# Attention, routed experts and gated MLP on one core: the routing steps of VectorE, the token matmuls and the first gathers in another order

## The diff under test

On TensorE, down product 0 goes to bank 7 and is cut in three: the token matmuls stand behind its fourth chunk and write into bank 6, and the transposes of block 1's h behind its sixth. On VectorE the factor steps stand ahead of `split_x(1)`, the steps to the lanes ahead of those to the tables, each half of `split_h(1)` stands by itself, and `y_copy(0)` behind `split_x(2)`. The register loads from the table stand behind `split_h(1)`. On ScalarE `split_h(1)` and `split_gv(0, 32)` stand ahead of the wait for the table, and the second half of h waits until down product 0 is done. GpSimd gathers block 2 ahead of the factors of the star.

```diff
--- before.py
+++ after.py
@@ -698,16 +698,16 @@
                 split_star_w2(kk)
 
             pool.sem_inc(y_free, 1)
+            for i in range(2):
+                pool.wait_ge(x_stored[i], 16 * (NT // 2))
             pool.wait_ge(f_stored, 32)
+            gather(2)
             for i in range(PEEL):
                 pool.indirect_dma_start(out=f_star[:, i, :], out_offset=None, in_=f_dram,
                                         in_offset=bass.IndirectOffsetOnAxis(ap=star_idx[:, i:i + 1], axis=0))\
                     .then_inc(f_gathered, 16)
-            for i in range(2):
-                pool.wait_ge(x_stored[i], 16 * (NT // 2))
             pool.wait_ge(table_ready, 1)
             blocks = pool.value_load(table[0:1, T_NB:T_NB + 1], min_val=NT, max_val=NBLK)
-            gather(2)
             gather(3)
             pool.wait_ge(rows_ready, 1)
             store(0)
@@ -866,11 +866,16 @@
             split_x(1)
             split_h(0)
             relu(1)
+            act.wait_ge(h_turned, 2)
+            for half in range(2):
+                if half:
+
+                    act.wait_ge(y_made, 1)
+                copy(h_hi[:, 4 * half:4 * half + 4, :], bank[3 + half][:, :].rearrange("p (k c) -> p k c", c=P)).then_inc(h_hi_ready, 1)
+            split_gv(0, 32)
             act.wait_ge(table_ready, 1)
             blocks = act.value_load(table[0:1, T_NB:T_NB + 1], min_val=NT, max_val=NBLK)
             next_kth = act.value_load(table[0:1, T_KTH + 2:T_KTH + 3], min_val=0, max_val=E - 1)
-            split_h(1)
-            split_gv(0, 32)
             split_x(2)
             with act.If(next_kth > 0):
                 split_w1(next_kth)
@@ -1196,7 +1201,7 @@
                                         ident[:, :])
                 last.then_inc(h_turned, 1)
 
-            def down(i, kth, chunks=range(KF)):
+            def down(i, kth, chunks=range(KF), b=5):
                 for kk in chunks:
                     if kk % 4 == 0:
                         pe.wait_ge(h_lo_ready[kk // 4], i + 1)
@@ -1204,9 +1209,9 @@
                         pe.wait_ge(w2_split, KF // 2 * kth + kk // 2 + 1)
                     hi = w2_hi[:, bass.ds(kth % 2, 1), kk, :]
                     lo = w2_lo[:, bass.ds(kth % 2, 1), kk, :]
-                    pe.matmul(bank[5][:, :], h_hi[:, kk, :], hi, start=(kk == 0), stop=False)
-                    pe.matmul(bank[5][:, :], h_hi[:, kk, :], lo, start=False, stop=False)
-                    last = pe.matmul(bank[5][:, :], h_lo[:, kk, :], hi, start=False, stop=(kk == KF - 1))
+                    pe.matmul(bank[b][:, :], h_hi[:, kk, :], hi, start=(kk == 0), stop=False)
+                    pe.matmul(bank[b][:, :], h_hi[:, kk, :], lo, start=False, stop=False)
+                    last = pe.matmul(bank[b][:, :], h_lo[:, kk, :], hi, start=False, stop=(kk == KF - 1))
                     if kk == KF - 1:
                         last.then_inc(y_made, 1)
 
@@ -1220,7 +1225,7 @@
             def tokens():
                 pe.wait_ge(hot_ready, 3)
                 for t in range(NT):
-                    last = pe.matmul(bank[7][:, 0:2 * NSLOT], lane_hot[:, t, :], block_val[:, t, :, :].rearrange("p a b -> p (a b)"),
+                    last = pe.matmul(bank[6][:, P:P + 2 * NSLOT], lane_hot[:, t, :], block_val[:, t, :, :].rearrange("p a b -> p (a b)"),
                                      start=(t == 0), stop=(t == NT - 1))
                 last.then_inc(token_done, 1)
 
@@ -1234,9 +1239,11 @@
             rank()
             turn_h(0)
             up(1, 0)
-            down(0, 0)
+            down(0, 0, range(0, 4), 7)
             tokens()
+            down(0, 0, range(4, 6), 7)
             turn_h(1)
+            down(0, 0, range(6, KF), 7)
             down(1, 0, range(0, KF // 2))
             pe.wait_ge(table_ready, 1)
             blocks = pe.value_load(table[0:1, T_NB:T_NB + 1], min_val=NT, max_val=NBLK)
@@ -1555,18 +1562,18 @@
             tile(NT - 1, 1, 8 * (NT - 2), last=2)
             x_star_copy(1)
 
-            def split_h(i):
-                for half in range(2):
+            def split_h(i, halves=(0, 1)):
+                for half in halves:
                     rows = slice(4 * half, 4 * half + 4)
                     dve.wait_ge(h_hi_ready, 2 * i + half + 1)
                     dve.tensor_tensor(h_lo[:, rows, :], bank[3 + half][:, :].rearrange("p (k c) -> p k c", c=P),
                                       h_hi[:, rows, :].bitcast(F32), ALU.subtract).then_inc(h_lo_ready[half], 1)
 
-            def y_copy(i):
+            def y_copy(i, b=5):
                 dve.wait_ge(y_made, i + 1)
 
                 dve.wait_ge(y_free, i + 1)
-                dve.tensor_scalar(y_cur[:, :], bank[5][:, :], fac[:, bass.ds(i, 1)], None, ALU.mult).then_inc(y_ready, 1)
+                dve.tensor_scalar(y_cur[:, :], bank[b][:, :], fac[:, bass.ds(i, 1)], None, ALU.mult).then_inc(y_ready, 1)
 
             dve.wait_ge(logit_ready, NT)
             first_best(TB).then_inc(onehot_ready, 1)
@@ -1577,7 +1584,6 @@
             dve.tensor_tensor(picked[:, later, :], out_l[:, later, :], onehot[:, later, :], ALU.mult).then_inc(dif_ready, 1)
             dve.wait_ge(dif_ready, 1)
             dve.tensor_reduce(fsum[:, 0, :], picked[:, :, :], AX.X, ALU.add).then_inc(sel_ready, 1)
-            split_x(1)
             dve.wait_ge(f_zeroed, 16)
             dve.wait_ge(gate_exp, 1)
             step(dve.tensor_reduce(fsum[:, 2, :], ex[:, :, :], AX.X, ALU.add))
@@ -1587,6 +1593,7 @@
                                           op0=ALU.add, op1=ALU.mult))
             dve.reciprocal(factor[:, :, :], bc(fsum[:, 3, :], XW - DM)).then_inc(factor_ready, 1)
 
+            split_x(1)
             dve.wait_ge(rank_done, 1)
             step(dve.tensor_tensor(over[:, :, :], bc(bank[6][:, NT * E:(NT + 1) * E], NT), bc_mid(iota_full[:, :], E), ALU.is_gt))
             step(dve.tensor_reduce(nblk[:, :], over[:, :, :], AX.X, ALU.add))
@@ -1598,54 +1605,52 @@
             step(dve.tensor_reduce(cum_blk, r_ee[0][:, :, :], AX.X, ALU.add),
                  dve.tensor_tensor(r_ee[1][:, :, :], upto[:, :, :], bc_mid(used, E), ALU.mult))
             split_h(0)
-            step(dve.tensor_tensor(base[:, :], cum_blk, nblk[:, :], ALU.subtract),
-                 dve.tensor_reduce(cum_used[:, :], r_ee[1][:, :, :], AX.X, ALU.add))
+            step(dve.tensor_tensor(base[:, :], cum_blk, nblk[:, :], ALU.subtract))
             step(dve.scalar_tensor_tensor(out=r_rank[:, :, :], in0=bc_mid(base[:, :], NT), scalar=float(P),
                                           in1=bank[6][:, 0:NT * E].rearrange("p (t e) -> p t e", e=E),
-                                          op0=ALU.mult, op1=ALU.add),
-                 dve.tensor_tensor(le_blk[:, :, :], bc_mid(cum_blk9[0:1, :], NSLOT), bc(iota_p[0:1, 0:NSLOT], C), ALU.is_le))
+                                          op0=ALU.mult, op1=ALU.add))
             step(dve.tensor_tensor(r_cand, r_rank[:, :, :], onehot[:, :, :], ALU.mult),
-                 dve.tensor_tensor(le_used[:, :, :], le_blk[:, :, :], bc_mid(used9[0:1, :], NSLOT), ALU.mult))
-            step(dve.tensor_reduce(slot[:, :], slot_part[:, :, :], AX.X, ALU.add),
-                 dve.tensor_reduce(table_f[:, T_KTH:T_KTH + NSLOT], le_used[:, :, :], AX.X, ALU.add))
-            step(dve.tensor_copy(slot_i[:, 0, :], slot[:, :]),
-                 dve.tensor_tensor(le_k[:, :, :], bc_mid(cum_used[0:1, :], E), bc(iota_p[0:1, 0:E], E), ALU.is_le))
+                 dve.tensor_reduce(cum_used[:, :], r_ee[1][:, :, :], AX.X, ALU.add))
+            step(dve.tensor_reduce(slot[:, :], slot_part[:, :, :], AX.X, ALU.add))
+            step(dve.tensor_copy(slot_i[:, 0, :], slot[:, :]))
             step(dve.tensor_scalar(slot_i[:, 1, :], slot_i[:, 0, :], 7, None, ALU.logical_shift_right),
                  dve.tensor_scalar(slot_i[:, 2, :], slot_i[:, 0, :], P - 1, None, ALU.bitwise_and))
-
-            step(dve.tensor_copy(slot_f[:, :, :], slot_i[:, 1:3, :]),
...
-            step(dve.tensor_scalar(table_f[:, T_EXP:T_EXP + E], table_f[:, T_EXP:T_EXP + E], float(E - 1), None, ALU.min))
-            dve.tensor_copy(table[:, 0:T_NB + 1], table_f[:, 0:T_NB + 1]).then_inc(table_ready, 1)
+            step(dve.tensor_copy(slot_f[:, :, :], slot_i[:, 1:3, :]))
             dve.tensor_tensor(lane_hot[:, :, :], bc(slot_f[:, 1, :], P), bc_mid(iota_p[:, :], NT), ALU.is_equal)\
                 .then_inc(hot_ready, 1)
             step(dve.tensor_tensor(block_hot[:, :, :], bc(slot_f[:, 0, :], NSLOT), bc_mid(iota_p[:, 0:NSLOT], NT), ALU.is_equal))
             dve.tensor_scalar(block_val[:, :, 0, :], block_hot[:, :, :], iota_me[:, 0:1], None, ALU.mult).then_inc(hot_ready, 1)
             dve.tensor_tensor(block_val[:, :, 1, :], block_hot[:, :, :], bc(iota_t[:, :], NSLOT), ALU.mult).then_inc(hot_ready, 1)
 
-            dve.wait_ge(table_ready, 1)
-            blocks = dve.value_load(table[0:1, T_NB:T_NB + 1], min_val=NT, max_val=NBLK)
```

(37 more changed lines are left out.)

## What the kernel has to compute

```python
def reference(q, k, v, moe_*, moe2_*):
    x = attention(q, k, v)                     # local window and block sums, 1536 x 512
    # routed experts: N=1536 tokens, D=512, E=8 experts, F=1024
    logits = x @ w_gate
    e_idx = argmax(logits, axis=1)
    gate_w = softmax(logits)[arange(N), e_idx]
    eom = 1 / (1 + exp(-(x @ w_output_gate)))
    for e in range(E):
        mask = e_idx == e
        h = maximum(x[mask] @ w1[e], 0)
        out[mask] = gate_w[mask] * eom[mask, e] * (h @ w2[e])
    # gated MLP, 512 -> 1536 -> 512
    return (sigmoid(out @ w_gate2) * (out @ w_val2)) @ w_out2
```

## Where the time went without the edit

| what | us |
|---|---|
| median of three runs | 611.09 |
| lowest and highest run | 609.93, 612.68 |
| the profiled execution's own time | 609.7 |
| its span in the profile | 608.1 |
| TensorE (PE) busy | 580.0 (95%) |
| VectorE (DVE) busy | 304.4 (50%) |
| ScalarE (ACT) busy | 245.0 (40%) |
| GpSimd (POOL) busy | 97.5 (16%) |

### Profiler output for the unedited kernel

The page is one execution under the profiler, slowest core; times in us unless marked ns, Lnnn a source line. Parts: engine busy times, 40 slices in busy tenths (PEclk is TensorE's granted clock), DMA queues, the critical chain, the costliest instruction groups (busy, mean ns, idle before and its releaser), DMA issues.

```text
span 608.1 us, 9679 instructions
## 1 busy us (share of the span) xinstructions
PE 580.0 (95%) x3060; PEld 493.9 (81%) x3061; DVE 304.4 (50%) x719; ACT 245.0 (40%) x546; POOL 97.5 (16%) x142
## 2 busy tenths in 40 slices
PE   5898999889799999999999999999999999999995
PEld 4798899788678888888888888888888888888884
DVE  7566678867746326432364343544344544333431
ACT  4666666522254226222333333443333434333321
POOL 5530500981211111111000000002000002000002
PEclk9999999889999999999999999999999999999998
DMA  9795337411564511351143333235333235333201
GB/s 258 170 253 148 86 113 259 163 58 8 166 217 168 194 36 52 104 194 48 36 138 105 103 104 91 67 102 174 104 105 86 86 88 169 108 103 93 80 1 70
DMA packets 100175, 71.54 MB, mean 118 GB/s; under 512 B 36144, under 2 KB 85296, under 8 KB 100144
## 3 DMA queue, kind: packets, MB, share of 16 engines
q1 hardware_dynamic: 96880, 60.59, 33.8%
q0 software_dynamic: 3264, 10.56, 5.1%
HBM read 61.31 MB, written 9.82 MB: 117 GB/s over the span
## 4 chain that ended last, share of the span: by engine, by line
PE 85%; DVE 8%; ACT 3%; issue 1%; DMA 1%; POOL 0%; POOLq 0%; SPq 0%; DVEq 0%; ACTq 0%
PE bank L1291 11%; PE bank L1293 11%; PE bank L1292 11%; PE bank L1302 5%; PE bank L1304 5%; PE bank L1303 5%; PE bank L1001 4%; PE bank L1207 4%; PE bank L1209 3%; PE bank L1208 3%; PE bank L1186 3%; PE bank L1188 3%; PE bank L1187 3%; PE bank L1009 2%; PE bank L1195 1%; PE bank L1036 1%
## 5 line engine op out<-in xcount | busy, mean ns | idle before, releaser
L1729 DVE TENSOR_TENSOR hid<-bank,sig 128x512 f32<-128x512 f32 x36 | 24.9, 692 | 137.9 <-PE bank L1293 137.9
L762 ACT ACTIVATE probs<-probs,neg_max 128x184 f32<-128x184 f32 x96 | 42.2, 440 | 39.4 <-DVE neg_max L1414 39.0
L723 POOL DMA_INDIRECT out_dram<-o_sb,out_idx x12 | 11.7, 976 | 287.0 <-ACT o_sb L729 284.2
L1291 PE MATMUL bank<-x_hi,w_hi_g 128*128 128x512 f32 x144 | 56.6, 393 | 0.0
L1293 PE MATMUL bank<-x_hi,w_lo_g 128*128 128x512 f32 x144 | 56.1, 390 | 0.0
L1304 PE MATMUL bank<-w_hi_o,hid_lo 128*128 128x512 f32 x144 | 56.1, 390 | 0.0
L1291 PE MATMUL bank<-x_hi,w_hi_v 128*128 128x512 f32 x144 | 56.1, 390 | 0.0
L1292 PE MATMUL bank<-x_lo,w_hi_g 128*128 128x512 f32 x144 | 56.1, 390 | 0.0
L1292 PE MATMUL bank<-x_lo,w_hi_v 128*128 128x512 f32 x144 | 56.1, 390 | 0.0
L1302 PE MATMUL bank<-w_hi_o,hid_hi 128*128 128x512 f32 x144 | 56.1, 390 | 0.0
L1303 PE MATMUL bank<-w_lo_o,hid_hi 128*128 128x512 f32 x144 | 56.1, 390 | 0.0
(11 more groups left out here) (259 smaller groups left out, 1224.7 us busy)
## 6 DMA issues: line engine op xcount, KB each, us to landing
stage_g<-in_moe_w_gate_dram SPq DMA_DIRECT2D x36, 256.0 KB, 3.1
stage_v<-in_moe_w_val_dram SPq DMA_DIRECT2D x36, 256.0 KB, 3.6
stage_o<-in_moe_w_out_dram SPq DMA_DIRECT2D x36, 256.0 KB, 2.6
w_raw<-in_moe_w_dram SPq DMA_DIRECT2D x4, 1024.0 KB, 6.1
w_raw<-in_moe_w_dram SPq DMA_DIRECT2D x2, 2048.0 KB, 11.5
y_tokens<-y_cur POOLq DMA_DIRECT2D x13, 256.0 KB, 2.3
q_in<-in_q_dram SPq DMA_DIRECT2D x12, 256.0 KB, 3.1
k_raw<-in_k_dram SPq DMA_DIRECT2D x16, 192.0 KB, 3.6
```

The lines of the kernel that those rows point to most:

```text
L1291: pe.matmul(bank[w][:, :], w_hi[u][w][:, cols], x2_hi[:, tg, kk, :], start=(kk == 0), stop=False)
```

## Expected

TensorE, busy 95% of the span, was taken to bound the kernel. VectorE's terms, 1.4 + 0.9 - 1.3 - 0.3 - 0.8, sum near 0, so the second hole takes back the first's gain: 610.8 us, range 609.0 to 612.4.

## Measured

The kernel now needs 0.51% more time.

| what | before | after |
|---|---|---|
| median, us (19 runs each) | 609.46 | 613.28 |
| lowest and highest, us | 607.99, 612.68 | 610.78, 614.78 |
| ratio to before, 95% interval | | 1.0051 [1.0034, 1.0067] |
| the profiled execution's own time, us | 609.7 | 614.78 |
| its span, us | 608.1 | 613.2 |

The kernel is slower, by 0.51% or about 3.1 us. As a shift, then, it said 0.3 us less, at most 1.3 us more, and 3.1 us more was measured. The profiled execution of after is the slowest of its 19 runs, and its attention, which the change doesn't touch, ended 1.4 us later than in the profile before.

A forecast was written before the change was run, and what follows sets the result against it.

The forecast's parts named there:

- TensorE's first hole: Down product 1 waits 1.65 us for h_lo; about 1.4 us of this was to go.
- the second hole: Transposes of block 2's tokens wait 1.80 us for x_cur, held by VectorE's queue; TensorE's wait was to become about 3.2 us.
- the wait ahead of xe_lo filled: On VectorE, the factor steps fill about 1.4 us of its 1.74 us wait ahead of xe_lo.
- y_cur taken out: On VectorE, y_cur with its small copy, about 0.9 us, goes out from ahead of x_cur.
- The wait for the first half of h_hi: VectorE must now wait about 1.3 us for the first half of h_hi.
- the two register loads: VectorE's two loads from the table, once hidden, stand open behind the last h_lo, costing 0.8 us.
- the table steps running alone: On VectorE, the table steps run nearly alone after the h_hi wait, costing some 0.3 us more.
- What the first hole gives, the second takes back: x_cur lands where it did, about 161.4; TensorE, done earlier, waits about 3.2 us, so the 1.4 us gain is lost.
- The strongest way to the other side: VectorE's loads and waits cost little, x_cur comes 2.5 to 3 us earlier, about 608.0 us; faster by over 0.5%: chance 0.14.

The follow-up runs named there:

- the first experiments: Four variants: x_cur early, wait filled, and register loads later against the kernel after; x_cur late against the kernel before. Ratios to before 0.9978, 1.0022, 1.0012 and 1.0079.

## Afterwards

### Why the kernel became slower, and where the prediction went wrong

The kernel became slower by 0.51%, about 3.1 us. The main cause is that VectorE's queue brings block 2's tokens (their copy, x_cur) 0.8 us later, so that TensorE, now done 1.45 us earlier with the work in front of it, waits for them for 4.06 us in one piece, and that around the end of such a wait its clock falls to half. In the profiled execution the twelve matmuls behind the wait took 0.43 us each instead of 0.23 us (granted clock 0.50 instead of 1.00), and the way from block 2's transposes to block 3's took 11.47 us instead of 8.71. Nearly the same wait, 4.00 us, in a kernel that differed only in the order of the gathers cost 1.58 us there (10.29 against 8.71 us). So 0.8 us of delay and 1.6 to 2.8 us of clock bracket the measured 3.1 us. Over all runs the mean granted clock has a median of 0.986 after (19 runs) and 0.991 before (31 runs, taken with the first experiments); 0.005 of 612 us, an estimate, is again about 3 us of work. That the clock is a cost of its own is shown two ways. With fourteen matmuls that nobody reads in the wait, x_cur as late as ever, the clock stayed at 1.00 and the kernel went from 1.0051 [1.0034, 1.0067] to 1.0022 [1.0007, 1.0038] of the time before. With the old order and x_cur alone delayed, a wait of 3.94 us brought the clock down, and the kernel took 1.0079 [1.0053, 1.0106], where the delay alone would have given 1.0036. The Trainium skill, "TensorE: Matmul & The Clock Gate", section "What's actually happening", says that an idle array is gated from 2.4 to 1.2 GHz and needs sustained work to come back. The traces agree: the granted clock after was 0.90 in the wait, 0.50 behind it and 1.00 later.

Point by point:

- The prediction said that TensorE's first hole, the 1.65 us that down product 1 waits for h_lo, closes by about 1.4 us: right. Down product 1 started 1.45 us earlier into the stage (14.66 against 16.11 us) and the wait for h_lo went.
- It said that the second hole, the 1.80 us that the transposes of block 2's tokens wait for x_cur, is made by VectorE's queue and not by the gather: right. With the gather sent 3.9 us later into the stage the ratio was 1.0052, as with it early.
- It added up when VectorE reaches x_cur, and came out near 0 (no later, no earlier): this missed by 0.8 us. The terms that brought time were right: 1.36 us of the wait ahead of xe_lo filled, 0.87 us of y_cur taken out. Those that cost it were too small. The wait for the first half of h_hi was 1.69 us, not 1.3; the two register loads stood open for 0.99 us, not 0.8; the wait for the token matmuls grew from 0.84 to 0.99 us, which was not in the sum. What remains for the table steps running alone is 0.21 us, near the 0.3 taken. The sum is 1.36 + 0.87 - 1.69 - 0.99 - 0.15 - 0.21 = -0.8 us, and TensorE's wait 4.06 us instead of 3.2.
- "What the first hole gives, the second takes back" is the step that failed. It priced a wait of TensorE by its length alone. Two short waits (1.65 and 1.80 us), behind both of which the clock stays at 1.00, were merged into one of 4.06 us, and the clock behind it, 1.6 to 2.8 us, was not in the sum at all. The range, 609.0 to 612.4, left no room for it. Whether the clock would also have fallen behind the 3.2 us that were forecast was not run: behind 2.98 us it held in one trace, behind 2.92 us in another it fell. So whether a right sum for x_cur would have saved the forecast stays open.
- The strongest way to the other side was x_cur 2.5 to 3 us earlier and a gain of about 3 us. It was partly there to be had. With x_cur's copies put right behind the last h_lo TensorE had no wait for them and no half clock there, and the ratio was 0.9978 [0.9954, 1.0001]. In that trace TensorE then waited 2.92 us for block 4, whose gather stands in GpSimd's queue behind the store of block 0, and that store took 7.3 us to land. With y_cur of block 0 earlier as well that wait was 0.78 us, but the time was 0.9989 [0.9972, 1.0006], so how much of the median this store costs stays open.

The place of the register loads matters. With them alone moved behind xe_lo of block 2 the wait fell to 2.98 us, the clock held in the profiled execution, and the kernel took 1.0012 [0.9988, 1.0036]. The Trainium skill, "DMA: Bandwidth & Descriptors", section "Latency and other measured facts", gives a `tensor_load` a floor of about 600 ns. If each of the two register loads is one, that would be 1.2 us, an estimate; here the two together left VectorE without an instruction for 0.99 us, and the measurement decides.

### What to carry to other kernels

Price a wait of TensorE by its length and by what the clock does behind it: here two holes of under 2 us were cheaper than one of 4 us, so closing the first can help to make the second expensive. Before a transfer is moved earlier, look whether its reader carries a wait at all; if the reader comes out of a queue without a gap, move work out of that queue first. Keep register loads from a fresh table out of the stretch in front of the step that feeds the bounding engine.

### What the runs showed of the hardware

- TensorE's clock after waits of the same kind, each read in one execution: 1.80 and 2.98 us: 1.00 throughout; 3.94 and 4.06 us: 0.53 and 0.50 right behind the wait; 4.00 us: 1.00 in the wait, 0.69 and 0.75 in the two stretches of about 3 us behind it. But a wait of 2.92 us, between blocks 3 and 4, also brought it down (0.64 over the 4.7 us behind it), so the length alone doesn't decide.
- How long the low level lasted differed between executions with nearly the same wait: 6 us (0.50) after 4.06 us, about 3 us (0.53) after 3.94 us.
- Fourteen matmuls of 128x512 without use, in 3.33 us of the wait, kept the clock at 1.00.
- A store of 256 KB sent while the weight loads ran took long to land: 7.2 us in the kernel before (sent at 163.56 us), 6.3 us in after, 7.3 us with x_cur first, where the median of the 13 such stores of the kernel before is 2.3 us. GpSimd's queue, which waits for the landing, sent the next gather 8.2 us behind the store before (171.78 us) and 8.4 us behind it with x_cur first.
